# A convolution and two wide MLPs on one core: setup of the taps, first weight splits and the place of the third convolution rearranged

**Trace summary.** The page is one execution under the profiler, slowest core; times in us unless marked ns, Lnnn a source line. Parts: engine busy times, 40 slices in busy tenths (PEclk is TensorE's granted clock), DMA queues, the critical chain, the costliest instruction groups (busy, mean ns, idle before and its releaser), DMA issues.

```text
span 1291.0 us, 14902 instructions
## 1 busy us (share of the span) xinstructions
PE 1253.8 (97%) x5772; PEld 1032.4 (80%) x5772; DVE 1040.7 (81%) x903; ACT 1042.2 (81%) x1025; POOL 611.0 (47%) x267
## 2 busy tenths in 40 slices
PE   7989999999999999999999999999999999999876
PEld 5878888888888888888888888888888888878654
DVE  4568888888788878878788888888878887887886
ACT  5677888888888888888888888888888888888774
POOL 0034454454544554544545445445454455454663
PEclk8999999999999999999999999999999999999987
DMA  7200000000000000000000000000000000000000
GB/s 195 73 14 1 1 27 1 26 1 1 26 1 26 1 26 1 1 26 1 26 1 27 1 1 26 1 26 1 1 26 1 26 1 13 1 1 14 0 13 13
DMA packets 24180, 21.35 MB, mean 17 GB/s; under 512 B 1998, under 2 KB 23086, under 8 KB 24110
## 3 DMA queue, kind: packets, MB, share of 16 engines
q1 hardware_dynamic: 23806, 19.35, 5.1%
q10 hardware_dynamic: 304, 1.05, 0.3%
HBM read 14.09 MB, written 6.29 MB: 16 GB/s over the span
## 4 chain that ended last, share of the span: by engine, by line
PE 90%; POOL 3%; DVE 3%; issue 2%; ACT 1%; DMA 0%; SPq 0%; POOLq 0%; ACTq 0%; DVEq 0%
PE h L750 43%; PE acc L760 9%; PE acc L769 8%; PE acc L770 8%; PE acc L762 8%; PE acc L761 8%; PE h L690 2%; POOL lo L354 1%; POOL den L349 1%; PE h L717 1%; PE h L716 1%; POOL pol L349 1%; PE h L704 0%; PE h L705 0%; DVE den L593 0%
## 5 line engine op out<-in xcount | busy, mean ns | idle before, releaser
L750 PE MATMUL h<-xs,wa 128*128 128x512 f32 x2530 | 610.1, 392 | 11.3 <-DVE den L599 4.7
L349 POOL TENSOR_TENSOR den<-den,rec 128x1024 f32<-128x1024 f32 x125 | 300.9, 2407 | 655.6 <-DVE den L599 410.8
L750 PEld LDWEIGHTS h<-xs,wa 128*128 128x128 f32 x2530 | 476.1, 189 | 118.9 <-DVE pol L607 8.7
L354 POOL TENSOR_TENSOR lo<-den,rec 128x1024 fp32r<-128x1024 f32 x124 | 299.4, 2414 | 6.7 <-DVE den L599 6.7
L587 DVE SCALAR_TENSOR_TENSOR hi<-pol,coef_a,rec 128x1024 fp32r<-128x1024 f32 x118 | 151.6, 1284 | 113.0 <-issue 70.2
L769 PE MATMUL acc<-lo,wb 128*128 128x512 f32 x512 | 200.7, 392 | 8.4 <-POOL lo L354 7.4
L760 PE MATMUL acc<-hi,wb 128*128 128x512 f32 x512 | 204.7, 400 | 3.0 <-DVE xs L580 1.7
L404 ACT ACTIVATE rec<-h 128x1024 f32<-128x1024 f32 x125 | 128.4, 1027 | 93.2 <-PE h L750 86.4
L761 PE MATMUL acc<-hi,wb 128*128 128x512 f32 x512 | 200.5, 392 | 0.0
L762 PE MATMUL acc<-hi,wb 128*128 128x512 f32 x512 | 200.4, 391 | 0.0
L770 PE MATMUL acc<-lo,wb 128*128 128x512 f32 x512 | 200.0, 391 | 0.0
(11 more groups left out here) (113 smaller groups left out, 957.8 us busy)
## 6 DMA issues: line engine op xcount, KB each, us to landing
out<-out_tok SPq DMA_DIRECT2D x16, 384.0 KB, 2.8
x_tok<-in_x SPq DMA_DIRECT2D x64, 82.5 KB
rec<-in_moe_w_out SPq DMA_DIRECT2D x4, 384.0 KB, 4.1
x_tok<-in_x SPq DMA_DIRECT2D x16, 78.0 KB
pol<-in_moe_w_out SPq DMA_DIRECT2D x3, 384.0 KB, 4.0
den<-in_moe_w_in SPq DMA_DIRECT2D x2, 512.0 KB, 5.5
rec<-in_moe_w_in SPq DMA_DIRECT2D x4, 256.0 KB, 5.2
pol<-in_moe_w_in ACTq DMA_DIRECT2D x1, 512.0 KB, 5.1
```

Source lines behind the costliest of these rows:

```text
L349: nc.gpsimd.tensor_tensor(den_of(n)[:, :], den_of(n)[:, :], rec[n % RECS][:, :], ALU.mult).then_inc(s_den, 1)
L354: nc.gpsimd.tensor_tensor(lo2[n % 2][:, :], den_of(n)[:, :], rec[n % RECS][:, :], ALU.mult).then_inc(s_lo2, 1)
L750: last = T.matmul(dst[:, half, :], lhs, xs[m][:, part, :], start=(j == 0), stop=(j == 4))
```

**Starting point.**

| What | Value |
|---|---|
| Time, median of 3 runs | 1294.95 us (1291.88 to 1295.78) |
| The profiled execution's own time | 1292.81 us |
| Its span in the trace | 1291.0 us |
| TensorE (PE) busy | 1253.8 us, 97% |
| VectorE (DVE) busy | 1040.7 us, 81% |
| ScalarE (ACT) busy | 1042.2 us, 81% |
| GpSimd (POOL) busy | 611.0 us, 47% |
| Chain that ended last | PE 90%, POOL 3%, DVE 3%, issue 2%, ACT 1% |
| Mean granted TensorE clock | 0.986 |

**Task.**

```python
w = weight - np.max(weight, axis=-1, keepdims=True)      # (8 heads, 7 taps)
w = np.exp(w)
w = w / (np.sum(w, axis=-1, keepdims=True) + 1e-09)
out = np.einsum('hk,bskhg->bshg', w, x_unf)              # causal window of 7
...
h = x @ w_in;  g = np.maximum(0.01 * h, h);  x = g @ w_out
...
h = x @ w_in
P = a[0] + a[1] * h + a[2] * h2 + a[3] * h3
Q = 1.0 + np.abs(b[0]) * np.abs(h) + np.abs(b[1]) * h2
g = P / (Q + 1e-06);  out = g @ w_out
```

**Patch.**

1. The taps come by one DMA instead of two. The tap that each of the 7 partitions owns, before read by a DMA of 56 single numbers, is now picked by a product with the 7 x 7 identity in `modulo` and a sum.
2. ScalarE's table for the exponential is loaded by an instruction ahead of everything else in its queue, then comes the DMA for the weight piece 0, then the exponential, and only then the two DMAs of weight piece 1.
3. The warm-up matmuls are 4 and 2 instead of 7 and 6.
4. Weight pieces 0 and 1 are split by halves of 512 columns: first halves before the first convolution's copy or around it, second halves after the transposed first block has been split.
5. The convolution of block 2 moves from step -1 to step 1. It goes to `acc[1]` instead of `h1`, and the first product into `acc[1]` (step 2) waits for its copies.

```diff
-CONV_1 = -4
+CONV_1, CONV_2 = -4, 1
-WARM_UP = (7, 6)
+WARM_UP = (4, 2)
-        taps = sb("taps", [K, H, K + 1])
+        taps = sb("taps", [K, H, K])
+        taps_own = sb("taps_own", [K, H, K])
         def conv_ps(c, half):
-            return front_ps(c)[0:CT, half, 0:conv_w].rearrange("p (h t g) -> p h t g", h=HEADS, t=CTILES)
+            ps = acc[1] if c < 3 else h1
+            return ps[0:CT, half, 0:conv_w].rearrange("p (h t g) -> p h t g", h=HEADS, t=CTILES)
+        def lo_done(k):
+            return k + 2
         def conv_block(n):
-            if n < -1:
-                return 1 if n == CONV_1 else -1
+            if n < STEPS - 1:
+                return 1 if n == CONV_1 else 2 if n == CONV_2 else -1
...
-            sp.dma_start(taps[:, :, 0:K], weight.partition_broadcast(K)).then_inc(s_taps, 16)
-            with nc.allow_non_contiguous_dma(reason="56 numbers"):
-                sp.dma_start(taps[:, :, K:K + 1], weight.rearrange("h (k o) -> k h o", o=1)).then_inc(s_taps, 16)
+            sp.dma_start(taps[:, :, :], weight.partition_broadcast(K)).then_inc(s_taps, 16)
...
+            def split_hi_part(k, part):
+                act.wait_ge(s_stage[k], staged(k))
+                cols = slice(part * PW // 2, (part + 1) * PW // 2)
+                nc.scalar.activation(wa[0][:, 2 * k, cols], stage[k][:, cols], ACT.Copy).then_inc(s_whi, 1)
...
+            nc.scalar.preload_act_table(ACT.Exp)
             stage_weights(act, 0)
-            stage_weights(act, 1)
             act.wait_ge(s_tap, 2)
             nc.scalar.activation(taps[:, :, :], taps[:, :, :], ACT.Exp).then_inc(s_tap, 1)
+            stage_weights(act, 1)
             nc.scalar.preload_act_table(ACT.Abs_reciprocal_sqrt)
...
-                if runs(conv_block(n), BLOCKS) and n != -1:
+                if runs(conv_block(n), BLOCKS) and n != CONV_2:
                     copy_conv(conv_block(n))
...
-                if n == -1:
-                    copy_conv(conv_block(n))
+                if n == CONV_2:
+                    copy_conv(2)
...
-            split_hi(0)
-            split_hi(1)
+            split_hi_part(0, 0)
+            split_hi_part(1, 0)
             copy_conv(0)
             split_xt(0)
+            split_hi_part(0, 1)
+            split_hi_part(1, 1)
             split_hi(2)
...
+            def split_lo_part(k, part):
+                dve.wait_ge(s_whi, 2 * part + k + 1)
+                cols = slice(part * PW // 2, (part + 1) * PW // 2)
+                V.tensor_tensor(wa[0][:, 2 * k + 1, cols], stage[k][:, cols], wa[0][:, 2 * k, cols].bitcast(F32),
+                                ALU.subtract).then_inc(s_wlo, 1)
...
+            dve.wait_ge(s_modulo, 2)
+            V.tensor_tensor(taps_own[:, :, :], taps[:, :, :], modulo[:, 0:K].unsqueeze(1).to_broadcast([K, H, K]),
+                            ALU.mult).then_inc(s_tap, 1)
             dve.wait_ge(s_tap, 4)
             V.tensor_scalar(stat[1], stat[1], 1e-9, None, ALU.add).then_inc(s_tap, 1)
             dve.wait_ge(s_tap, 5)
+            V.tensor_reduce(stat[0], taps_own[:, :, :], op=ALU.add, axis=AX_X).then_inc(s_tap, 1)
+            dve.wait_ge(s_tap, 6)
             V.reciprocal(stat[2], stat[1]).then_inc(s_tap, 1)
-            dve.wait_ge(s_tap, 6)
-            V.tensor_tensor(stat[0], taps[:, :, K], stat[2], ALU.mult).then_inc(s_taps_ready, 1)
+            dve.wait_ge(s_tap, 8)
+            V.tensor_tensor(stat[0], stat[0], stat[2], ALU.mult).then_inc(s_taps_ready, 1)
...
-            split_lo(0)
+            split_lo_part(0, 0)
             copy_conv(0)
-            split_lo(1)
+            split_lo_part(1, 0)
             split_xt(0)
+            split_lo_part(0, 1)
+            split_lo_part(1, 1)
             split_lo(2)
...
-                if convolves and n != -1:
+                if convolves and n != CONV_2:
                     if conv_block(n) > 1:
                         h1_free()
                     convolve(conv_block(n))
...
-                        if k0 % STEPS == 0:
+                        if k0 == 0:
+                            pe.wait_ge(s_conv_a, 3)
+                            pe.wait_ge(s_conv_b, 1)
+                        elif k0 % STEPS == 0:
...
-                if n == -1:
+                if n == CONV_2:
                     up_1()
-                    h1_free()
-                    convolve(conv_block(n))
+                    convolve(2)
```

More of the change, by code:

```diff
@@ L224, in split_with @@
             return done, done + sum(share[m0:m0 + 1])
+        def lo_done(k):
+            return k + 2
         def wb_split(k0):
-            return order.index(PIECES // 2 + 2 * k0 // PF) + 1
+            return lo_done(order.index(PIECES // 2 + 2 * k0 // PF) + 1)
         def conv_block(n):
-            if n < -1:
-                return 1 if n == CONV_1 else -1
+            if n < STEPS - 1:
+                return 1 if n == CONV_1 else 2 if n == CONV_2 else -1
             return (n + LEAD + STEPS + XT_AT - CONV_AT) // STEPS if n % STEPS == CONV_AT else -1
@@ L271, in stage_weights @@
             if k >= STAGES:
-                eng.wait_ge(s_wlo, k - STAGES + 1)
+                eng.wait_ge(s_wlo, lo_done(k - STAGES + 1))
             if j < 4:
@@ L400, in absolute @@
                     act.wait_ge(s_coef, 2)
-                    act.wait_ge(s_wlo, 2 * PIECES)
+                    act.wait_ge(s_wlo, lo_done(2 * PIECES))
                 act.wait_ge(s_h2, n + 1)
@@ L522, in split_lo @@
                 slot = k % STAGES
-                dve.wait_ge(s_whi, k + 1)
+                dve.wait_ge(s_whi, k + 3)
                 if j < 4:
@@ L541, in _ @@
             V.memset(one[:, :], 1.000001).then_inc(s_coef, 1)
-            dve.wait_ge(s_taps, 32)
+            dve.wait_ge(s_taps, 16)
             stat = [tap_stat[:, k, :] for k in range(3)]
-            V.tensor_reduce(stat[0], taps[:, :, 0:K], op=ALU.max, axis=AX_X).then_inc(s_tap, 1)
+            V.tensor_reduce(stat[0], taps[:, :, :], op=ALU.max, axis=AX_X).then_inc(s_tap, 1)
             dve.wait_ge(s_tap, 1)
-            V.tensor_tensor(taps[:, :, :], taps[:, :, :], stat[0].unsqueeze(2).to_broadcast([K, H, K + 1]),
+            V.tensor_tensor(taps[:, :, :], taps[:, :, :], stat[0].unsqueeze(2).to_broadcast([K, H, K]),
                             ALU.subtract).then_inc(s_tap, 1)
             dve.wait_ge(s_tap, 3)
-            V.tensor_reduce(stat[1], taps[:, :, 0:K], op=ALU.add, axis=AX_X).then_inc(s_tap, 1)
+            V.tensor_reduce(stat[1], taps[:, :, :], op=ALU.add, axis=AX_X).then_inc(s_tap, 1)
+            dve.wait_ge(s_modulo, 2)
+            V.tensor_tensor(taps_own[:, :, :], taps[:, :, :], modulo[:, 0:K].unsqueeze(1).to_broadcast([K, H, K]),
+                            ALU.mult).then_inc(s_tap, 1)
             dve.wait_ge(s_tap, 4)
@@ L790, in step @@
                     if n == 0:
-                        pe.wait_ge(s_wlo, PIECES + 4)
+                        pe.wait_ge(s_wlo, lo_done(PIECES + 4))
                     wait(pe, s_pol, n)
@@ L825, in up_1 @@
                     if runs(m0, PAIRS):
+                        if m0 == STEPS // 4:
+                            pe.wait_ge(s_wlo, lo_done(2))
                         if m0 == STEPS // 2:
-                            pe.wait_ge(s_wlo, 5)
-                        if convolves and conv_block(n) > 1 and n != -1:
+                            pe.wait_ge(s_wlo, lo_done(5))
+                        if convolves and conv_block(n) > 2:
                             pe.wait_ge(s_conv_a, conv_block(n) + 1)
                             pe.wait_ge(s_conv_b, conv_block(n) - 1)
-                        if n == 0:
-                            pe.wait_ge(s_conv_a, 3)
-                            pe.wait_ge(s_conv_b, 1)
                         if leaves:
```

**After the run.** The kernel needs nearly the same time, 0.32% less.

| | Before | After |
|---|---|---|
| Median of 20 runs | 1293.14 us (1291.31 to 1297.35) | 1289.13 us (1287.11 to 1292.10) |
| Ratio, 95% interval | | 0.9968 [0.9960, 0.9975] |
| Profiled execution: own time, span | 1292.81, 1291.0 us | 1288.59, 1286.8 us |
| TensorE busy | 1253.8 us | 1251.9 us |
| VectorE, ScalarE busy | 1040.7, 1042.2 us | 1041.1, 1043.6 us |

The kernel is faster by 3.2 to 5.2 us, 4.1 us at the ratio's middle. That is 0.25% to 0.40%, so the interval holds the line of 0.3% between the outcomes "faster" and "within 0.3%". In the traces, step 3 begins at 97.64 us before and at 93.78 us after, and from there to the end it is 1193.4 and 1193.0 us: the time comes from the first 100 us.

The account below looks back on a forecast made before the run. TensorE was taken to set the end from the first real product on (chain of waits 90% PE). Start 3.3 us plus step 1's hole 1.7 us gave 5.0 us, so 1290.0 us; range 1286.0 to 1293.3.

Parts of the forecast that it names:

- The taps' DMA: At the start: the remaining DMA lands near 3.6, 2.1 us earlier, so the bands come 1.7 us earlier.
- The two added VectorE operations: At the start, before the bands: the mask and its sum add two short operations of about 0.2 us each.
- The exponential's table: At the start: loading it first takes work off an engine that was idle then, so nothing was counted.
- The warm-ups: Between bands and first convolution: with two matmuls instead of six, it starts about 1.6 us sooner after its bands.
- The hole at step 1: TensorE idle 2.64 us before step 2: the moved convolution (1.80 us) fills most, the clock stays up, 1.7 us saved.
- The feared way to a slower kernel: Hole of 2.1 us at step -1, clock low there and through the first convolution, piece 1 late: 1297 us; slower 0.03.
- Weight piece 1: At the start: sent later, it still lands before it is needed; coming late belonged to the way to 1297 us.

**Why the prediction was right in direction and size, and which of its steps failed.**

**The main cause.** The change made the kernel faster by a ratio of 0.9968 [0.9960, 0.9975], 4.1 us of 1293.14. Two of its five parts account for it. With only the DMA of 56 single numbers replaced by the mask, the kernel ran at a ratio of 0.9984 [0.9975, 0.9993]: the first reduction of the taps started at 2.23 us and not 5.76. With only the third convolution (that of block 2) moved from step -1 to step 1, it ran at 0.9990 [0.9982, 0.9999]: TensorE's next 20 matmuls took 4.85 us and not 6.41. With both it ran at 0.9959 [0.9946, 0.9971]. The place of the exponential's table, the warm-ups (matmuls of an identity that nobody reads) and the split of the first weights by halves show no gain on top: the kernel with the two parts alone was no slower than the whole change within the intervals. The table's place and the halves were not tried by themselves.

**The forecast of the total (5.0 us, to 1290.0) was close, in part by luck.** The median was 1289.13 us. The gain was 4.1 us, 0.9 us less than forecast. The time still came out 0.9 us below the forecast, because the kernel before has a median of 1293.14 us over 20 runs, and the forecast was taken from 1294.95 us, that of the first three.

**The taps' DMA was the right cause, and its size was too low.** The prediction had the remaining DMA land 2.1 us earlier and the bands (the matrix of taps that the convolution multiplies with) ready 1.7 us earlier. The reduction that the DMA releases started at 2.22 us and not 5.76, 3.54 us earlier. With the mask alone, the second band was cut 2.25 us earlier (9.85 us, was 12.10), because the seven first warm-ups then held the taps' small products until 5.12 us. In the whole change, with four of them and the table loaded first, those products started at 3.97 us and the band was cut 3.41 us earlier (8.69). The two added VectorE operations were to cost about 0.4 us; the stretch from the reduction to the first small product grew from 1.71 us (5.76 to 7.47) to 1.75 us (2.22 to 3.97), because each was issued in the shadow of the operations beside it: 3.10 and 3.33 lie between 2.98 and 3.46, where the next ones of the old chain start. The Trainium skill, page "DMA: Bandwidth & Descriptors", section "Rules for kernel authors", says that a strided last dimension becomes one descriptor per element. The trace agrees: packets under 512 B went from 1998 to 1886, 112 fewer, two for each of the 56 numbers.

**The exponential's table could count only with fewer warm-ups.** The prediction counted nothing for it. With the mask alone, the table load ran from 2.43 to 3.71 us behind the weight DMAs in ScalarE's queue, and the sum after the exponential started at 4.00 us; with the load in front it started at 2.98 us. This is 1.0 us on the way to the bands, but with seven first warm-ups it was hidden: the small products started at 5.12 us with the load in front as well as without. With four, which ended at 3.91 us, it would have held the small products (3.97 us) and so the bands, and from there not in full: the convolution then waited for its input, whose last DMA released it at 9.35 us, 0.66 us after the second band. No run shows a gain of time from it.

**The warm-ups were the step that failed.** The prediction took the 1.6 us by which the convolution starts sooner after its bands for a gain of 1.6 us, and so held the convolution at the 2.46 us of one execution. With only the warm-ups reduced, the convolution started 1.54 us earlier, but it took 3.32 us, the first product came 0.68 us earlier, step 3 began 0.43 us later, and the kernel ran at 0.9996 [0.9986, 1.0006], about 0.5 us faster at the middle. In the changed kernel the convolution started 0.66 us after its second band, not 2.02, but took 3.53 us: 0.3 us were left of this term at the first product. The missed condition is that the first convolution has no fixed cost: its 16 matmuls take 1.80 us later in the same execution (at 41.93 us and at 79.49 us), so 3.53 us is about the pace of the lower clock. In the six profiled executions with the old warm-ups it took anything from 2.11 to 3.33 us, 2.46, 3.33 and 3.19 us in three that have the same start. That fewer warm-ups make it slower is therefore not shown; that its duration can take back what was cut from waiting is. The Trainium skill, page "TensorE: Matmul & The Clock Gate", section "What's actually happening", states that the default state is throttled and activity releases it. The trace agrees: before the change, 14 matmul entries of the identity from 1.84 us took 3.36 us (0.24 us each), and 16 such entries in the hole at step 1 took 1.95 us (0.12 us each).

**A second cost was missed: the clock fell at the first products.** The prediction's sum has no term for it. In the changed kernel the granted clock read 0.50 from 17 to 18 us; 17 matmuls took 5.43 us instead of 4.12. Ahead of the fall TensorE was busy 0.28 of the microsecond from 13, 0.80 from 14 and 0.42 from 15. Such a stretch does not settle it: with the mask and the moved convolution alone the shares from 14, 15 and 16 us were 0.26, 0.82 and 0.40, and the clock stayed up. Nor is the fall the work of the change alone. Among the profiled executions that kept 7 and 6 warm-ups, three showed the fall (with the convolution moved, with the hole filled, and the changed kernel with the old warm-ups) and three did not (the kernel before, the mask alone, the mask with the moved convolution). Both profiled executions with 4 and 2 showed it. The falls go with a first convolution of 3.06 us or more, the others with 2.63 us or less. Whether fewer warm-ups make the fall more frequent stays open; eight executions can't tell.

**The hole at step 1 was right in mechanism and in size.** The prediction had the moved convolution fill TensorE's idle time of 2.64 us at step 1 and keep the clock up, for 1.7 us. The idle time became 0.93 us, the next 20 products took 4.87 us and not 6.41, and the granted clock read 1.00 where it had read 0.50: 1.54 us. It was no accident of one execution: in the three profiled executions with the idle time of 2.64 us the products took 6.41, 6.42 and 6.44 us, in the five with 0.83 to 0.94 us they took 4.83 to 4.87 us. The strongest check is the kernel in which the convolution stayed and eight useless matmuls filled the hole: 4.83 us for the products and a ratio of 0.9984 [0.9976, 0.9993]. So no work had to leave step -1; a busy TensorE was all that was needed.

**The feared way to a slower kernel did not come.** The prediction's way to a slower kernel was that taking the convolution out of step -1 opens a hole of 2.1 us there, behind which the clock falls, and that weight piece 1, the second of the first weights, comes late. That hole was 1.97 us in the changed kernel, and 1.97 or 1.98 us in the three others with the moved convolution; in all four TensorE's next 20 products kept their pace (4.70 us). Weight piece 1 was there for its first half at 9.26 us, ahead of the convolution's end at 12.88 us.

**Where the sum balances.** Between the two profiled executions, before and after, the first product is 3.70 us earlier, the fall of the clock there costs 1.3 us, and the hole at step 1 gives 1.54 us: 3.9 us, and step 3 begins 3.86 us earlier. The 3.70 us are 3.41 us at the bands, for which the prediction had 1.7, and 0.3 us behind them, for which it had 1.6 as the gain of the warm-ups; step 1 was to give 1.7 us. The errors have opposite signs and, with the fall of the clock that was not foreseen, met in a total that looks right: that is luck. A balance of single executions is no more exact than they are: with the same start the first product came at 19.28, 20.73 and 20.68 us.

**What to carry to other kernels.**

A gap of TensorE costs its own length and, where the clock falls, the slow work behind it as well (here 1.5 us behind one of 2.64 us, nothing behind one of 1.97 us): look at the pace of the matmuls after each gap, and move into it work that is needed anyway. Do not count the first work of TensorE at the duration that one execution shows for it: the same convolution took 2.11 to 3.53 us at the start, and 1.80 us later. Look first at a tiny DMA of single elements at the head of a chain: here it held the chain by 3.5 us and the kernel by 2.1 us, and a mask made on the chip did the same for nearly nothing.

**What the runs showed of the hardware that had not been expected.**

The granted clock in the profile's rows reads 1.00 from the start of each of the eight profiled executions until the first fall that it shows, whatever the pace. In the changed kernel it reads 1.00 from 9 to 13 us, where the 16 matmuls of a convolution take 3.53 us; the same 16 take 1.80 us at 79.49 us, also at 1.00. So ahead of the first recorded fall only the duration of a known instruction tells the clock.

The landing of the 56 single numbers varied. The reduction that waits for them started at 5.76, 5.82, 6.24 and 6.32 us in the four profiled kernels that had this DMA, and between 2.20 and 2.23 us in the four that had only the other one.
